# A two-layer network behind a decayed linear attention: a rewritten gate, a new order of preparation and weight loads, another order where layer 2 begins, and y stored by chunks

### What is the reference?

```python
def attention(q, k, v, alpha):                 # 4 batches, 8 heads, 768 steps, 48 wide
    for t in range(S):
        state = alpha[:, :, t, :, None] * state + einsum('bhd,bhe->bhde', k[:, :, t], v[:, :, t])
        y[:, :, t] = einsum('bhd,bhde->bhe', q[:, :, t], state)

x = y.transpose(0, 2, 1, 3).reshape(3072, 384)
h = x @ w_in                                   # 384 -> 2048
g = where(h >= 1, h, where(h <= -1, 0, (h + 1)**2 / 4))
x2 = g @ w_out                                 # 2048 -> 384
h = x2 @ w2_in
out = (h * cos(h)) @ w2_out
```

### What does the change do?

- The gate of layer 1: ScalarE computes r = relu((h + 1) / 4) from PSUM in one operation, VectorE then max(min(r, 0.5) * r, r - 0.25), which is a quarter of the gate; the evacuation multiplies by 4. A hidden product waits for r of the step before. g's high part goes to the end of ScalarE's step.
- Keys are prepared two chunks ahead, so that between the mask and the states only queries are made; keys and queries have semaphores of their own. ScalarE does one chunk's guards ahead of the first scores, not two, and loads the two constants.
- SyncE issues the weight load for step m + 7 at the head of iteration m; before, that for m + 6 came after the y store, the x load and the loads of the attention. y is stored after every chunk in runs of 64 elements; before, after every second chunk in runs of 128.
- Where layer 2 begins, three hidden products are issued ahead of an output product, not two; the last output of layer 1 is evacuated ahead of the sine and of g's parts, a sine on one column stands before layer 2, and the last three weight splits and the check of the guards move into the first steps of layer 2.

Left out of the diff are names of semaphores, two constants and the path for decays out of range, which does not run here.

```diff
@@ -149,7 +149,7 @@
         def sp_load_raw(sp, g):
             m = g % 2
             if g >= 2:
-                sp.wait_ge(sem["kq"], 2 * (g - 1))
+                sp.wait_ge(sem["qi"], g - 1)
                 sp.wait_ge(sem["gd"], GUARDS * (g - 1))
             sp.dma_start(raw_sb[:, m, 0:D_COLS], raw[g, :, 0:D_COLS]).then_inc(sem[f"la{m}"], 16)
             sp.dma_start(raw_sb[:, m, D_COLS:], raw[g, :, D_COLS:]).then_inc(sem[f"lb{m}"], 16)
@@ -167,17 +167,21 @@
                 sp.wait_ge(s[name], count)
             sp.dma_start(w_raw[:, J % RAWS, :], (w1, w2)[J // FT][J % FT]).then_inc(s[f"wld{J % RAWS}"], 16)
 
-        def sp_store_y(sp, ht):
-            sp.wait_ge(sem["ylo"], 4 * (ht + 1))
-            rows = x1_dram[ht].rearrange("l (p h e) (c t) -> h c e (l p) t", p=PAIRS, h=2, c=2)
+        def sp_store_y(sp, g):
+            sp.wait_ge(sem["ylo"], 2 * (g + 1))
+            rows = x1_dram[g // 2].rearrange("l (p h e) (c k t) -> k h c e (l p) t", p=PAIRS, h=2, c=2, k=2)
             for c in range(2):
                 for half in range(2):
-                    src = y_hl[half * HALF_P:half * HALF_P + D, c, :, :, :, :].rearrange("e l p k t -> e (l p) (k t)")
-                    sp.dma_start(rows[half ^ c, c], src).then_inc(sem["x1st"], 16)
-
-        def sp_load_x(sp, s, ht, stored):
+                    src = y_hl[half * HALF_P:half * HALF_P + D, c, :, :, g % 2, :].rearrange("e l p t -> e (l p) t")
+                    sp.dma_start(rows[g % 2, half ^ c, c], src).then_inc(sem[f"yst{g % 2}"], 16)
+
+        def sp_load_x(sp, s, ht):
             k, half = divmod(ht, 2)
-            sp.wait_ge(s["x1st"], stored)
+            if s is sem:
+                for c in range(2):
+                    sp.wait_ge(sem[f"yst{c}"], 64 * (ht + 1))
+            else:
+                sp.wait_ge(rep["x1st"], 128 * HTS)
             if k >= 2:
                 sp.wait_ge(s["h"], FT * (k - 1))
             dst = x_hl[:, k % 2, :, :, half * 2 * CHUNK:(half + 1) * 2 * CHUNK].bitcast(F32)
@@ -224,7 +228,7 @@
             dve.wait_ge(sem[f"lb{m}"], 16 * (g // 2 + 1))
             if g >= 2:
                 dve.wait_ge(sem["sc"], g - 1)
-            dve.tensor_tensor(kx_sb[:, m, :], k_raw(m), dec_sb[:, 0, :], ALU.mult).then_inc(sem["kq"], 1)
+            dve.tensor_tensor(kx_sb[:, m, :], k_raw(m), dec_sb[:, 0, :], ALU.mult).then_inc(sem["kx"], 1)
 
         def dve_prep_p(dve, g):
             m = g % 2
@@ -236,7 +240,7 @@
                 dve.wait_ge(sem["y"], g - 1)
             q = q_raw(m).rearrange("r (p c n) -> r p c n", p=PAIRS, c=2)
             dve.tensor_tensor(qi_sb[:, m, :, :, 0:SUB], q, dec_sb[:, 1, :].rearrange("r (p c n) -> r p c n", p=PAIRS, c=2),
-                              ALU.mult).then_inc(sem["kq"], 1)
+                              ALU.mult).then_inc(sem["qi"], 1)
 
         def act_guard(act, g, i):
             m = g % 2
...
@@ -365,8 +370,8 @@
         def act_y(act, g):
             for c in range(2):
                 act.wait_ge(sem["y"], g + 1)
-                if g >= 2 and g % 2 == 0:
-                    act.wait_ge(sem["x1st"], 64 * (g // 2))
+                if g >= 2:
+                    act.wait_ge(sem[f"yst{g % 2}"], 64 * (g // 2))
                 act.activation(y_hl[:, c, 0, :, g % 2, :].bitcast(F32R), y_bank(c), ACT.Copy).then_inc(sem["yhi"], 1)
 
         def dve_y(dve, g):
@@ -403,7 +408,7 @@
                     name, count = lo_done(j)
                     pe.wait_ge(s[name], count)
                 if m >= 1:
-                    pe.wait_ge(s["hc"], m)
+                    pe.wait_ge(s["ar"], m)
                 pe_hidden(pe, j, t % 2, H_BANK).then_inc(s["h"], 1)
             else:
                 i = m - STEPS
@@ -431,22 +436,21 @@
                     mm.then_inc(s["ob"], 1)
             mm.then_inc(s["o"], 1)
 
-        def act_copy_relu(act, s, m):
+        def act_ramp(act, s, m):
             act.wait_ge(s["h"], m + 1)
             if m >= 2:
                 act.wait_ge(s["gm"], m - 1)
-            act.activation(h_sb[:, m % 2, :], ps[:, H_BANK, :], ACT.Copy).then_inc(s["hc"], 1)
-            act.wait_ge(s["hc"], m + 1)
-            act.activation(a_sb[:, m % 2, :], h_sb[:, m % 2, :], ACT.Relu, bias=HALF, scale=0.5).then_inc(s["ar"], 1)
+            act.activation(a_sb[:, m % 2, :], ps[:, H_BANK, :], ACT.Relu, bias=QUARTER, scale=0.25).then_inc(s["ar"], 1)
 
         def dve_gate(dve, s, m):
             dve.wait_ge(s["ar"], m + 1)
-            dve.scalar_tensor_tensor(a_sb[:, m % 2, :], a_sb[:, m % 2, :], 1.0, a_sb[:, m % 2, :], ALU.min, ALU.mult)\
+            dve.scalar_tensor_tensor(h_sb[:, m % 2, :], a_sb[:, m % 2, :], 0.5, a_sb[:, m % 2, :], ALU.min, ALU.mult)\
                 .then_inc(s["ss"], 1)
             dve.wait_ge(s["ss"], m + 1)
             if m >= 2:
                 dve.wait_ge(s["gh"], m - 1)
-            dve.tensor_tensor(g_sb[:, m % 2, :], h_sb[:, m % 2, :], a_sb[:, m % 2, :], ALU.max).then_inc(s["gm"], 1)
+            dve.scalar_tensor_tensor(g_sb[:, m % 2, :], a_sb[:, m % 2, :], 0.25, h_sb[:, m % 2, :], ALU.subtract, ALU.max)\
+                .then_inc(s["gm"], 1)
 
         def act_g_hi(act, s, m):
             act.wait_ge(s["gm"], m + 1)
@@ -497,13 +501,14 @@
                 o_done(act, s, t, k)
                 if t >= 1:
                     act.wait_ge(s["x2st"], 16 * t)
-                act.activation(o_hl[:, 0, k, :].bitcast(F32R), ps[:, O_BANK + k, :], ACT.Copy).then_inc(s["ohi"], 1)
+                act.activation(o_hl[:, 0, k, :].bitcast(F32R), ps[:, O_BANK + k, :], ACT.Copy, scale=4.0)\
+                    .then_inc(s["ohi"], 1)
 
         def dve_evac1(dve, s, t):
             for k in range(KT):
                 dve.wait_ge(s["ohi"], KT * t + k + 1)
-                dve.tensor_tensor(o_hl[:, 1, k, :].bitcast(F32R), ps[:, O_BANK + k, :], o_hl[:, 0, k, :], ALU.subtract)\
-                    .then_inc(s["olo"], 1)
+                dve.scalar_tensor_tensor(o_hl[:, 1, k, :].bitcast(F32R), ps[:, O_BANK + k, :], 4.0, o_hl[:, 0, k, :],
+                                         ALU.mult, ALU.subtract).then_inc(s["olo"], 1)
 
         def act_evac2(act, s, t):
             for k in range(KT):
@@ -524,8 +529,10 @@
             pe_h(pe, s, 0)
             pe_h(pe, s, 1)
             for n in range(2 * STEPS):
-                if n + 2 < 2 * STEPS:
+                if n <= STEPS:
                     pe_h(pe, s, n + 2)
+                if STEPS <= n < 2 * STEPS - 3:
+                    pe_h(pe, s, n + 3)
                 if slots is not None:
                     slots(pe, n)
                 pe_o(pe, s, n)
@@ -534,29 +541,30 @@
 
         def act_mlp(act, s, urgent=None, later=None):
             for m in range(STEPS):
-                act_copy_relu(act, s, m)
+                act_ramp(act, s, m)
                 if evacuated(m) is not None:
                     act_evac1(act, s, evacuated(m))
                 if urgent is not None:
                     urgent(act, m)
-                act_g_hi(act, s, m)
                 if m + EARLY_W < FT:
                     act_w_hi(act, s, m + EARLY_W)
                 if m >= STEPS - FT + 3:
                     act_w_hi(act, s, FT + m - (STEPS - FT + 3))
                 if later is not None:
                     later(act, m)
-            for J in range(2 * FT - 3, 2 * FT):
-                act_w_hi(act, s, J)
+                act_g_hi(act, s, m)
+            act.activation(table_sb[:, 1:2], table_sb[:, 0:1], ACT.Sin)
             for m in range(STEPS, 2 * STEPS):
                 act_turn(act, s, m)
+                if evacuated(m) == TILES - 1:
+                    act_evac1(act, s, TILES - 1)
                 if m > STEPS:
                     act_g_hi(act, s, m - 1)
-                if evacuated(m) == TILES - 1:
-                    act_evac1(act, s, TILES - 1)
                 act_sin(act, s, m)
                 if evacuated(m) is not None and evacuated(m) >= TILES:
                     act_evac2(act, s, evacuated(m) - TILES)
+                if STEPS + 2 <= m < STEPS + 5:
+                    act_w_hi(act, s, 2 * FT - 5 + m - STEPS)
             act_g_hi(act, s, 2 * STEPS - 1)
             act_evac2(act, s, TILES - 1)
 
@@ -574,20 +582,21 @@
                     w_lo(dve, s, FT + m - (STEPS - FT + 3))
                 if later is not None:
                     later(dve, m)
-            for J in range(2 * FT - 3, 2 * FT):
-                w_lo(dve, s, J)
-            if judge is not None:
-                judge(dve)
             for m in range(STEPS, 2 * STEPS):
                 dve_frac(dve, s, m)
+                if evacuated(m) == TILES - 1:
+                    dve_evac1(dve, s, TILES - 1)
                 if m > STEPS:
                     dve_g_lo(dve, s, m - 1)
-                if evacuated(m) == TILES - 1:
-                    dve_evac1(dve, s, TILES - 1)
                 dve_g2(dve, s, m)
+                if STEPS + 2 <= m < STEPS + 5:
+                    w_lo(dve, s, 2 * FT - 5 + m - STEPS)
```

(85 more changed lines are left out.)

### What does the profiler show before the change?

How to read it: one execution, slowest core, us unless ns; L and a number is a source line. 1 busy time by engine, 2 the same in 40 slices (tenths; PEclk the granted TensorE clock), 3 DMA queues, 4 the chain that set the end, 5 groups by cost and what they waited for, 6 DMA issues and landing times.

```text
span 942.9 us, 16165 instructions
## 1 busy us (share of the span) xinstructions
PE 882.9 (94%) x6444; PEld 713.5 (76%) x6444; DVE 622.9 (66%) x1048; ACT 486.6 (52%) x887; POOL 19.1 (2%) x20
## 2 busy tenths in 40 slices
PE   6568699999999999999999989999999999999997
PEld 5446477777777777778888768888888888888885
DVE  6958578777877767776567665556655565556653
ACT  5545455455654655654466544454544444544543
POOL 1011000000000000000000000000000000000000
PEclk7579899999999999999999989999999999999999
DMA  6663542513332441330245230100200200200001
GB/s 205 200 199 108 142 126 72 170 58 109 119 98 78 160 128 41 109 116 31 68 151 167 84 134 1 67 34 1 101 1 1 100 1 17 85 1 0 34 1 37
DMA packets 47489, 79.13 MB, mean 84 GB/s; under 512 B 3376, under 2 KB 31024, under 8 KB 45872
## 3 DMA queue, kind: packets, MB, share of 16 engines
q1 hardware_dynamic: 47408, 78.03, 25.9%
HBM read 54.43 MB, written 23.59 MB: 83 GB/s over the span
## 4 chain that ended last, share of the span: by engine, by line
PE 60%; DVE 14%; ACT 12%; issue 9%; DMA 4%; SPq 1%; ACTq 0%; DVEq 0%
PE ps L393 30%; PE ps L428 28%; DVE a_sb L444 3%; ACT a_sb L440 3%; DVE g_sb L449 3%; ACT h_sb L438 2%; DVE dec_sb L232 2%; ACT junk L249 2%; ACT junk L254 2%; DMA x_dram<-y_hl 1%; DVE g_hl L459 1%; DMA x_hl<-x_dram 1%; ACT g_hl L455 1%; DMA w_raw<-w 1%; PE ps L269 1%
## 5 line engine op out<-in xcount | busy, mean ns | idle before, releaser
L393 PE MATMUL ps<-x_hl,w_hl 128*128 128x512 f32 x1728 | 431.5, 394 | 28.8 <-ACT h_sb L438 24.0
L428 PE MATMUL ps<-g_hl,w_hl 128*128 128x512 f32 x1728 | 430.4, 394 | 5.7 <-DVE o_hl L505 5.2
L393 PEld LDWEIGHTS ps<-x_hl,w_hl 128*128 128x128 f32 x1728 | 324.5, 190 | 108.9 <-issue 21.8
L428 PEld LDWEIGHTS ps<-g_hl,w_hl 128*128 128x128 f32 x1728 | 322.2, 188 | 76.7 <-DVE g_hl L459 6.8
L455 ACT ACTIVATE g_hl<-g_sb 128x512 fp32r<-128x512 f32 x192 | 120.6, 628 | 157.8 <-DVE g_sb L449 154.0
L459 DVE TENSOR_TENSOR g_hl<-g_sb,g_hl 128x512 fp32r<-128x512 f32 x192 | 132.0, 688 | 41.1 <-ACT g_hl L455 40.3
L466 ACT ACTIVATE h_sb<-ps,bias 128x512 f32<-128x512 f32 x96 | 66.2, 690 | 138.2 <-PE ps L393 137.8
L472 DVE TENSOR_SCALAR a_sb<-h_sb 128x512 f32<-128x512 f32 x96 | 40.9, 426 | 145.2 <-ACT h_sb L466 145.2
L444 DVE SCALAR_TENSOR_TENSOR a_sb<-a_sb 128x512 f32<-128x512 f32 x96 | 66.3, 691 | 65.5 <-ACT a_sb L440 63.6
L480 ACT ACTIVATE h_sb<-a_sb 128x512 f32<-128x512 f32 x96 | 60.7, 632 | 66.3 <-DVE a_sb L475 66.3
L486 DVE TENSOR_TENSOR g_sb<-ps,h_sb 128x512 f32<-128x512 f32 x96 | 66.4, 692 | 9.8 <-ACT h_sb L480 0.7
(11 more groups left out here) (49 smaller groups left out, 352.7 us busy)
## 6 DMA issues: line engine op xcount, KB each, us to landing
w_raw<-w SPq DMA_DIRECT2D x32, 384.0 KB, 4.5
raw_sb<-raw SPq DMA_DIRECT2D x24, 448.0 KB, 4.1
x_dram<-y_hl SPq DMA_DIRECT2D x48, 192.0 KB, 3.0
x_hl<-x_dram SPq DMA_DIRECT2D x12, 768.0 KB, 5.0
x_dram<-o_hl SPq DMA_DIRECT2D x6, 1536.0 KB, 6.1
x_hl<-x_dram SPq DMA_DIRECT2D x6, 1536.0 KB, 6.5
v_sb<-v_in SPq DMA_DIRECT2D x24, 256.0 KB, 4.5
raw_sb<-raw SPq DMA_DIRECT2D x24, 228.4 KB, 3.0
```

The source lines that it names most:

```text
L393: mm = pe.matmul(ps[:, bank, :], w_hl[:, j, a, k * P:(k + 1) * P], x_hl[:, slot, c, k, :], start=k == 0 and i == 0, stop=k == KT - 1 and i ...
L428: mm = pe.matmul(ps[:, O_BANK + k, :], w_hl[:, j, a, DM + k * P:DM + (k + 1) * P], g_hl[:, m % 3, c, :], start=j == 0 and i == 0, stop=j = ...
```

### What were the times without the change?

| what | before |
|---|---|
| time, median of 3 | 941.82 us (940.31 to 941.93) |
| profiled execution: time, span | 944.75 us, 942.9 us |
| granted TensorE clock, mean of the span | 0.968 |
| TensorE busy | 882.9 us (94%) |
| VectorE busy | 622.9 us (66%) |
| ScalarE busy | 486.6 us (52%) |
| DMA, mean over the span | 84 GB/s |
| hidden products: busy, idle just before them | 431.5 us, 28.8 us |
| output products: busy, idle just before them | 430.4 us, 5.7 us |

### Faster or slower?

Run time went down by 2.5%.

The changed kernel took 918.92 us (median of four, 917.46 to 919.77) against 941.88 us before (median of four, one execution more than in the table of before): a ratio of 0.9753, 95% interval 0.9729 to 0.9777, or 23.0 us less.

The account below looks back on a forecast made before the run. The prediction took TensorE to bound the kernel almost everywhere, so only its standing time could be won: 10 + 8 + 7 + 3 = 28 us, giving 914 us, between 904 and 923.

Parts of the forecast that it names:

- the prologue: Before the first product: keys off VectorE's chain save some 0.8 us a chunk, 4 us, less 1 us for a raw load.
- the weight loads: Near 105 us in layer 1: loads issued at the head remove TensorE's 8.52 us wait and the slow product after, 10 us.
- the gate: Layer 1: one ramp, and g's high part behind the guards, win 8 us of 15.5 us in TensorE's other 24 waits.
- the start of layer 2: Where layer 2 begins: earlier evacuation and one more hidden product remove the 5.19 us wait and slow product, 7 us.
- the way to lose: 19 later chunks: g's high part holds output products 1.5 us in both busy steps, 57 us, about 971 us; slower 0.04.
- the y store and x load before the first product stay: Before the first product: these two transfers were taken to remain as before, with no gain or loss counted for them.
- The price of 1 us: Before the first product: loss counted for a raw load that now stands behind a y store, taken off 4 us.

### Why was the prediction right, and where its sum was off?

The forecast was 914 us between 904 and 923, and 918.92 us were measured. Its sum was 28 us won and 23.0 came.

The main cause of the result: waits on TensorE's path were taken away at three places. Put back one at a time in the changed kernel, the late weight loads cost 11.6 us (930.55 us), the gate of copy and relu 7.6 us (926.50) and the old order at the start of layer 2 7.5 us (926.42). That is 26.7 us together. Two other parts of the change cost time: with g's high part back in its old place the kernel took 914.93 us, 4.0 less, and with y stored in pairs again 915.95 us, 3.0 less. These sum to 19.7 us won, and 23.0 were measured. They need not add up, since one part sets what another can save, and what the earlier keys and the rest of the prologue did was not run by itself.

The profiles of before and after give the same account stage by stage, by the moments at which ScalarE starts the first operation of a step. Up to the first step 1.5 us were lost (3 won were counted for the prologue). From there to step 7 11.6 us were won (10 counted for the weight loads), to the last step of layer 1 7.8 (8 counted for the gate), and from there to the end 7.6 (7 counted for the start of layer 2). The parts overlap a little: the gate also works before step 7. That is 25.5 us; it is 2.5 more than the medians show, since the profiled execution of before was a long one.

- **The weight loads, counted with 10 us: right.** Before, ScalarE stood 7.93 us for a weight block whose load was behind a y store and an x load in SyncE's order, TensorE stood 8.52 us behind it, and the next product ran at 3.88 us instead of 2.20. That wait and the slow product went with the order, and with the loads put back a wait of 5.71 us and a product of 4.18 us returned.
- **The start of layer 2, counted with 7 us: right.** The 5.19 us wait for the evacuation and the 4.18 us product behind it became no wait and a 2.20 us product; with the old order put back, a wait of 5.19 us and a product of 3.87 us returned. The sine's table was no longer between the evacuation and the first gate: ScalarE loads it at 514.73 for 1.28 us, while TensorE still works on the last steps of layer 1; before, it did so at 541.08, and TensorE stood from 541.58. The Trainium skill, "ScalarE: Activation LUTs", section "What ACT_TABLE_LOAD costs", gives about 1283 ns for that instruction, and the trace agrees.
- **The gate, counted with 8 us for two reasons together: one of them was wrong, and the size came out by luck.** The prediction said that one ramp replaces copy and relu, and that g's high part behind the guards fills time in which ScalarE waits. The ramp is the reason: without it 7.6 us come back. The late place of the high part costs 4.0 us: with it undone, the steps from 7 to the end of layer 1 gain 12.9 us on the kernel before, where the changed kernel gains 7.8. It does fill ScalarE's idle time, but VectorE then waits for it, 72.1 us in all instead of 41.1. That VectorE's next gate, and so the next ramp and the next hidden product, come later for it is read from the order of the program; TensorE's idle time of 2.0 us against none from step 17 to step 66 agrees, but not all of the 4.0 us is placed. The prediction had looked at the engine that was idle and not at the one that needed its result. It did name this place as the way to lose, at 57 us through the output products; those did not wait at all (0.0 us idle), the hidden products did.
- **The prologue, counted with 3 us: wrong, and the one stage clearly below its term.** The prediction said that the keys off VectorE's chain save 0.8 us a chunk and that a raw load behind a y store gives 1 us back. The first hidden product started at 54.04 instead of 52.63 us, so 1.4 us were lost and the term was off by 4.4 (in five profiles with the same transfers up to the x load the product started at 53.12 to 54.85, which makes it 3.5 to 5.2). The step that failed is the one that left transfers out: "the y store and x load before the first product stay". First, the keys two chunks ahead need their raw data sooner. Those of chunk 3 waited behind the store of a single chunk and those of chunk 5 behind the first x load, so VectorE stood 2.28 and 1.35 us for them; with y in pairs the first of these waits was gone and the product started at 51.91. Second, the last store that the first product needs was issued behind four loads, and the x load went out 4.66 us after it (3.17 to 4.97 in the five profiles), not 2.62 as before. With two of those loads, 640 KB, moved behind the x load, it was 1.71 us. The price of 1 us that the prediction put on a raw load behind a y store was too small, and the wait of a store behind loads it put at nothing.

That a store waits for loads ahead of it fits the Trainium skill, "DMA: Bandwidth & Descriptors", section "Queues, rings and completion order": the transfers that one engine issues share one ring on each of the 16 DMA engines, and each engine takes the descriptors in ring order. The run with the two loads moved agrees: 1.71 us against 3.17 to 4.97 with the same store. The page's section "Specifications" asks for 512 B or more in a piece for the full rate, and the change halves the runs of y to 256 B, with 41009 packets under 512 B instead of 3376; the 1.71 us were measured with the short runs, so the short runs alone do not explain the longer ones.

### What carries over to other kernels?

Before work is moved into an engine's idle time, find who waits for its result: the late high part filled ScalarE's gaps and cost 4.0 us, while VectorE stood for it 31 us longer in all. On an in-order transfer queue, put a load that will be needed at a known step ahead of stores that wait for results (11.6 us here), and put loads that can wait behind the store and reload that the next stage hangs on. When a chain of compute is shortened, ask which transfers must now come sooner, and whether they can.

### What did the runs show of the hardware?

A wait of TensorE can cost more than its length. Before the change, the product of nine matmuls behind a wait of 8.52 us took 3.88 us and the one behind 5.19 us took 4.18, instead of 2.20; with the old order at the start of layer 2 put back, the one behind 5.19 us took 3.87. The granted clock was 0.56 of full speed over each of these three (0.50 is the lower level, 1.2 of 2.4 GHz). Not every wait did that: with the weight loads put back, the product behind a wait of 2.92 us took 2.29 us at 1.00, and those behind 3.16 and 5.71 us took 2.98 and 4.18 at 0.74 and 0.50. The granted clock was 0.50 all through the stretch from 36 to 56 us in the changed kernel, in which TensorE is busy 8.27 of 20 us, and 1.00 in the stretch from step 17 to step 66, in which it is busy 236.34 of 238.30 us. It is also not the same from run to run: behind a wait of 0.93 us in both, the second hidden product took 3.94 us in the changed kernel (granted clock 0.55) and 2.32 with g's high part early (1.00).
